# Scores of two heads on the two row halves of the array, from raw Q and K turned once, with VectorE copying the turned last key blocks between its row maxima

## The diff under test

Q and K of a pair are loaded with the two heads side by side (64 + 64 columns) and turned raw, three units per pair in place of five. ScalarE copies each turned unit twice, once rounded and once raw; GpSimd subtracts the two for the remainder. Scores are then three products of 64 contraction rows (rounded x rounded, remainder x rounded, rounded x remainder), head 0 on array rows 0 to 63 and head 1 on rows 64 to 127. Two tiles, one of each head, form a slot; a pair has four slots, the last one with the ninth tile. PSUM holds three score buffers in place of two; the two banks of the turned tiles are given up, and turned tiles, units and sums share the two remaining banks. The fifth key blocks of a slot's tiles are turned into one bank and copied by VectorE in one instruction after the slot's first two maxima; ScalarE copies the other four blocks of each tile. The swap of Q by DMA goes away.

```diff
-    UNITS = 5
+    UNITS = 3
+    SLOTS = 4
+    ROWS = 3
-        rows_ps = top.enter_context(nc.psum_tensor("rows_ps", [P, 2, 2, 512], F32))
-        turn_a = top.enter_context(nc.psum_tensor("turn_a", [P, 512], F32))
-        turn_b = top.enter_context(nc.psum_tensor("turn_b", [P, 512], F32))
+        rows_ps = top.enter_context(nc.psum_tensor("rows_ps", [P, ROWS, 2, 512], F32))
+        work_bank = [bank_c, bank_d]
...
-            def swap_q(d, e):
-                need(sp, qk_copied, 2 * UNITS, d, UNITS * e + REM_UNIT + 1)
-                for a, b in ((0, D), (D, 0)):
-                    sp.dma_start(q_t[a:a + D, e, 1, :, :].bitcast(F32), q_t[b:b + D, e, 0, :, :].bitcast(F32)).then_inc(q_swapped[e], 16)
...
# GpSimd
+            def qk_lo_part(d, e, u):
+                need(pool, raw_copied, 2 * UNITS, d, UNITS * e + u + 1)
...
+                lo(qk_t[(slice(None), e, 1) + at], turned_raw[(slice(None),) + at], qk_t[(slice(None), e, 0) + at], qk_lo)
...
# VectorE
+            def copy_rem(d, s):
+                u = s - 2
+                need(dve, x_summed, 2 * GROUPS, d, summed_before(last_of(u)))
+                need(dve, rem_turned, BODY_SLOTS, d, u + 1)
+                dve.tensor_copy(rem_place(u), rem_as(u, turn_banks(s)[3])).then_inc(rem_copied, 1)
+
+            def slot(d, s):
+                a, last = first_of(s), last_of(s)
+                if slot_lives(d, s - 1):
+                    mask(d, last_of(s - 1))
+                    sum_eps(d, s - 1)
+                    invert(d, s - 1)
+                if slot_lives(d, s):
+                    maximum(d, a)
+                    maximum(d, a + 1)
+                if slot_lives(d, s - 2):
+                    copy_rem(d, s)
+                if slot_lives(d, s):
+                    mask(d, a)
+                    if last > a + 1:
+                        maximum(d, last)
+                        mask(d, a + 1)
...
# ScalarE
+            def unit_hi(d, e, u, bank):
+                need(act, qk_turned, 2 * UNITS, d, UNITS * e + u + 1)
+                need(act, scored, BODY, d, TILES * (e - 1))
+                copy_unit(qk_t[:, e, 0, :, :], u, bank).then_inc(qk_hi, 1)
+
+            def unit_raw(d, e, u, bank):
+                need(act, qk_lo, 2 * UNITS, d, UNITS * (e - 1) + u + 1)
+                copy_unit(turned_raw[:, :, :], u, bank).then_inc(raw_copied, 1)
...
+                if turns:
+                    copy_turned(d, first_of(u), bank_1)
...
+                if later and j >= 2:
+                    unit = Q_UNIT if j == 2 else K_UNIT
+                    unit_hi(d, pair + 1, unit, unit_bank(s - 1, unit))
+                    unit_raw(d, pair + 1, unit, unit_bank(s - 1, unit))
+                if turns:
+                    copy_turned(d, first_of(u) + 1, bank_2)
...
+                if here:
+                    exponential(d, first_of(s))
...
# TensorE
-            def score(d, m):
...
-                need(pe, masked, BODY, d, m - 1)
...
-                        ins = pe.matmul(rows_ps[:, m % 2, a, 0:HS], q_t[:, e, o, head, cols],
-                                        k_t[:, e, head, HS * a:HS * (a + 1)],
+            PARTS = ((0, 0), (1, 0), (0, 1))
+            def score_two(d, s):
+                e, m = s // SLOTS % 2, first_of(s)
+                need(pe, qk_lo, 2 * UNITS, d, UNITS * (s // SLOTS + 1))
+                need(pe, masked, BODY, d, m + 1 - ROWS + 1)
+                at = slice(P * (s % SLOTS), P * (s % SLOTS) + P)
+                for a in range(2):
+                    for i, (x, y) in enumerate(PARTS):
+                        for h in range(2):
+                            rows = slice(D * h, D * h + D)
+                            ins = pe.matmul(rows_ps[:, (m + h) % ROWS, a, 0:HS], qk_t[rows, e, x, 0, at],
+                                            qk_t[rows, e, y, 1, HS * a:HS * (a + 1)],
+                                            start=(i == 0), stop=(i == len(PARTS) - 1))
...
+                first_turn()
+                if j < 2:
+                    second_turn()
+                scores()
+                if j == 2:
+                    unit(REM_UNIT)
+                if j >= 2:
+                    second_turn()
+                if j == 1:
+                    third_turn()
+                rem_turns()
+                if j == 0:
+                    sums(0)
+                elif j == 1:
+                    unit(Q_UNIT)
+                elif j == 2:
+                    unit(K_UNIT)
                 else:
...
+                    sums(1)
```

More of the change, by code:

```diff
@@ L381, in tile_lives, with slot_lives, pair_lives @@
             return lives(d, m, BODY, TILES * PAIRS)
+        def slot_lives(d, s):
+            return lives(d, s, BODY_SLOTS, SLOTS * PAIRS)
+        def pair_lives(d, pair):
+            return lives(d, pair, 2, PAIRS)
         def tile3_lives(d, t):
             return lives(d, t, FULL, TILES3)
[L386 to L396, removed]
-        def summed_before(m):
[L400 to L410, removed]
+        def first_of(s):
+            return TILES * (s // SLOTS) + 2 * (s % SLOTS)
@@ new lines, in last_of, with tiles_of, slot_of, group_of @@
+        def last_of(s):
+            return first_of(s) + (2 if s % SLOTS == SLOTS - 1 else 1)
+        def tiles_of(s):
+            return range(first_of(s), last_of(s) + 1)
+        def slot_of(m):
+            return SLOTS * (m // TILES) + min(m % TILES // 2, SLOTS - 1)
+        def group_of(m):
+            return 0 if m % TILES < 4 else 1
+        def place_of(m):
+            i = m % TILES
+            if i == TILES - 1:
+                return p_t[1][:, :, 0:FULL, 2 * P:WIDE].rearrange("p h b n -> p b h n")
+            at = i // 2 % 2 * P
+            return p_t[group_of(m)][:, i % 2, 0:FULL, at:at + P]
@@ new lines, in turned_as, with banks_of, turn_banks @@
+        def turned_as(m, bank):
+            if m % TILES == TILES - 1:
+                return bank[:, :].rearrange("p (b h n) -> p b h n", b=FULL, h=2)
+            return bank[:, :].rearrange("p (b n) -> p b n", b=FULL)
+        def summed_before(m):
+            return GROUPS * (m // TILES - 1) + group_of(m) + 1 + SUMS_AHEAD
+        def banks_of(s):
+            pair = s // SLOTS
+            return work_bank[pair % 2], work_bank[1 - pair % 2]
+        def turn_banks(s):
+            f, g = banks_of(s)
+            return ((f, g, None, f), (f, g, f, g), (g, f, None, g), (g, f, None, g))[s % SLOTS]
@@ L431, in lo @@
                 pool.tensor_tensor(dst, src, rounded.bitcast(F32), ALU.subtract).then_inc(done, 1)
[L433 to L454, removed]
+            def qk_lo_part(d, e, u):
+                need(pool, raw_copied, 2 * UNITS, d, UNITS * e + u + 1)
+                at = (slice(None), slice(FULL * P, PW)) if u == REM_UNIT else \
+                    (0 if u == Q_UNIT else 1, slice(0, FULL * P))
+                lo(qk_t[(slice(None), e, 1) + at], turned_raw[(slice(None),) + at], qk_t[(slice(None), e, 0) + at], qk_lo)
             def threshold(d, m):
@@ L488, in x0_part @@
                 lo(x_l[:, 0, t, :], x_raw[:, t, :], x_h[:, 0, t, :], x0_lo)
-            def body(d):
[L491 to L509, removed]
@@ L511, in _ @@
-            pool.wait_ge(pads_zeroed, PADS)
[L512 to L516, removed]
+            def slot(d, s):
+                e, j = s // SLOTS + 1, s % SLOTS
+                for n in range(3):
+                    if n < len(tiles_of(s - 1)) and slot_lives(d, s - 1):
+                        normalise(d, tiles_of(s - 1)[n])
+                    if n < len(tiles_of(s)) and slot_lives(d, s):
+                        threshold(d, tiles_of(s)[n])
+                if not pair_lives(d, e):
+                    if s < 0:
+                        x0_part(j)
+                    return
+                if j == 0:
+                    w1_part(d, e, 0)
+                elif j == 1:
+                    w1_part(d, e, 1)
+                    w1_part(d, e, 2)
+                elif not (isinstance(d, int) and d == 0 and e == 0):
+                    if j == 2:
+                        qk_lo_part(d, e, Q_UNIT)
+                    else:
+                        qk_lo_part(d, e, REM_UNIT)
+                        qk_lo_part(d, e, K_UNIT)
@@ L519, in split_x @@
+            def body(d):
+                for s in range(-SLOTS, SLOTS):
+                    slot(d, s)
+            pool.wait_ge(pads_zeroed, PADS)
+            bodies(pool, BODIES1, body)
+            for s in range(-SLOTS, 1):
+                slot(BODIES1, s)
             def split_x(d, e, t):
@@ L704, in body @@
             def body(d):
-                for m in range(BODY):
-                    slot(d, m)
+                for s in range(-SLOTS, SLOTS):
+                    slot(d, s)
             bodies(dve, BODIES1, body)
-            for m in range(TURN_LAG):
-                slot(BODIES1, m)
+            for s in range(-SLOTS, 2):
+                slot(BODIES1, s)
             def step(d, m):
```

(203 more changed lines are left out.)

345 lines of the change are left out of this document (94 added, 251 removed).

## What the kernel has to compute

```python
q, k, v: (4, 8, 576, 64) f32; tau = 0.02; w_in (512, 2048), w_out (2048, 512); w2_in (512, 1024), w2_out (1024, 512)

scores = scale * q @ k.T                                  # scale = 64 ** -0.5
thresh = max(scores, -1) - tau
scores = where(scores >= thresh, scores, -1e9)
attn = exp(scores - max(scores, -1))
attn = attn / (sum(attn, -1) + 1e-9)
x = (attn @ v) with the heads put side by side            # (2304, 512)
h = x @ w_in;  g = where(h >= 1, h, where(h <= -1, 0, (h + 1) ** 2 / 4));  x = g @ w_out
h = x @ w2_in; solu = h * softmax(h); out = layernorm(solu) * g_ln @ w2_out
```

## The kernel as it stood

| what | before |
|---|---|
| median of 3 runs | 980.9 us |
| the profiled execution / its span | 980.26 us / 978.5 us |
| TensorE matmul busy in the span | 951.0 us (97%) |
| VectorE / ScalarE / GpSimd busy | 499.8 / 434.3 / 496.4 us |
| first MLP, 470 to 800 us: TensorE busy | 329.92 of 330.00 us |
| attention, 200 to 300 us: TensorE busy | 97.36 of 100.00 us |
| granted TensorE clock in the attention windows | 1.00 |

### Profiler output for the unedited kernel

One profiled execution on the slowest core, in us unless ns is written; L12 is line 12 of the kernel. 1 busy time (PEld: TensorE's weight loads), 2 busy tenths in 40 slices (PEclk: granted clock), 3 DMA queues, 4 the chain that ended last, 5 costly groups with the idle time before them and its releaser, 6 DMA issues.

```text
span 978.5 us, 19978 instructions
## 1 busy us (share of the span) xinstructions
PE 951.0 (97%) x6400; PEld 826.1 (84%) x6400; DVE 499.8 (51%) x1177; ACT 434.3 (44%) x826; POOL 496.4 (51%) x777
## 2 busy tenths in 40 slices
PE   5999999999999999999999999999999999999998
PEld 4777667776776679999999999999999888888886
DVE  5777787777877735423232322323243644444443
ACT  3767677766776644433232332333233522223321
POOL 6777777777777557633324333333375333333330
PEclk9999999999999999999999999999999999999999
DMA  5434344343442210101000000010024111111101
GB/s 140 106 99 115 109 126 132 91 114 95 139 117 73 74 42 1 50 1 44 7 25 25 25 24 24 24 46 24 0 90 127 36 55 44 43 43 50 47 22 33
DMA packets 62646, 60.67 MB, mean 62 GB/s; under 512 B 13328, under 2 KB 54288, under 8 KB 62608
## 3 DMA queue, kind: packets, MB, share of 16 engines
q1 hardware_dynamic: 51152, 46.02, 17.3%
q10 hardware_dynamic: 11456, 14.16, 4.3%
HBM read 36.18 MB, written 14.16 MB: 51 GB/s over the span
## 4 chain that ended last, share of the span: by engine, by line
PE 92%; issue 3%; DVE 2%; ACT 1%; DMA 0%; POOL 0%; ACTq 0%; DVEq 0%; SPq 0%; POOLq 0%
PE rows_ps L1164 20%; PE rows_ps L1118 10%; PE rows_ps L1220 10%; PE bank_d L1101 8%; PE turn_a L1081 6%; PE turn_a L1184 5%; PE turn_b L1184 5%; PE bank_d L1184 5%; PE bank_c L1184 5%; PE bank_d L1242 5%; PE bank_c L1242 5%; PE bank_c L1069 3%; DVE probs L665 1%; PE turn_b L1086 1%; PE turn_a L1230 1%
## 5 line engine op out<-in xcount | busy, mean ns | idle before, releaser
L431 POOL TENSOR_TENSOR act_l<-gate,act_h 128x288 fp32r<-128x288 f32 x128 | 103.1, 806 | 224.0 <-ACT act_h L944 224.0
L724 DVE TENSOR_TENSOR gate<-rows_ps,half_relu 128x288 f32<-128x288 f32 x128 | 58.7, 458 | 263.3 <-ACT half_relu L940 263.3
L1164 PE MATMUL rows_ps<-x_h,wi_h 128*128 128x288 f32 x512 | 151.7, 296 | 0.0
L1164 PE MATMUL rows_ps<-x_h,wi_l 128*128 128x288 f32 x512 | 151.2, 295 | 0.0
L1164 PE MATMUL rows_ps<-x_l,wi_h 128*128 128x288 f32 x512 | 150.5, 294 | 0.0
L665 DVE SCALAR_TENSOR_TENSOR probs<-rows_ps,thresh,probs 128x576 f32<-128x576 f32 x144 | 117.4, 815 | 47.5 <-ACT probs L853 45.8
L1118 PE MATMUL rows_ps<-k_t,q_t 128*128 128x288 f32 x640 | 124.8, 322 | 14.9 <-DVE probs L665 12.9
L1118 PEld LDWEIGHTS rows_ps<-k_t,q_t 128*128 128x128 f32 x640 | 91.8, 193 | 46.4 <-issue 29.4
L827 ACT ACTIVATE p_t<-turn_a 128x512 f32<-128x512 f32 x144 | 86.3, 599 | 97.3 <-PE turn_a L1081 96.0
L944 ACT ACTIVATE act_h<-gate 128x288 fp32r<-128x288 f32 x128 | 57.2, 447 | 154.0 <-PE bank_d L1184 89.9
L659 DVE TENSOR_REDUCE row_max<-rows_ps 128x1 f32<-128x576 f32 x144 | 108.5, 753 | 21.8 <-PE rows_ps L1118 21.5
(11 more groups left out here) (137 smaller groups left out, 2073.0 us busy)
## 6 DMA issues: line engine op xcount, KB each, us to landing
q_t<-q_t SPq DMA_DIRECT2D x30, 320.0 KB, 4.4
stage<-in_moe_w_in SPq DMA_DIRECT2D x24, 256.0 KB, 3.1
x_raw<-x_scratch SPq DMA_DIRECT2D x8, 576.0 KB, 4.0
x_scratch<-x_sb ACTq DMA_DIRECT2D x8, 576.0 KB, 3.2
q_raw<-in_q SPq DMA_DIRECT2D x16, 256.0 KB, 2.7
k_raw<-in_k SPq DMA_DIRECT2D x16, 256.0 KB, 2.7
v_raw<-in_v SPq DMA_DIRECT2D x16, 256.0 KB, 2.8
wo_raw<-in_moe_w_out SPq DMA_DIRECT2D x8, 512.0 KB, 4.3
```

The source lines that it names most:

```text
L431: pool.tensor_tensor(dst, src, rounded.bitcast(F32), ALU.subtract).then_inc(done, 1)
L1164: ins = pe.matmul(rows_ps[:, 0, m % 2, 0:CH], w[:, t, P * f:P * f + P], x[:, e, t, :], start=(i == 0), stop=(i == len(jobs) - 1))
```

## Measured

Run time went up by 7.8%.

The changed kernel takes 1056.82 us (median of 4 runs, 1055.74 to 1059.47) against 980.92 us: 1.0781 times as long, with a 95% interval of 1.0759 to 1.0803. The change costs 75.9 us. The span of the profiled execution grew from 978.5 to 1054.5 us. The first MLP, which before had the stretch from 470 to 800 us, has 546 to 876 us now, with TensorE busy for 329.93 of 330 us: the 76 us were lost ahead of it, in attention.

What follows compares the result with a forecast made beforehand. The prediction took TensorE to bound attention, with no engine bounding alone afterwards. 2.1 us less a pair times 16 pairs (34 us) and about 4 us at the head, MLPs unchanged, gave 943 us against 980.92, range 912 to 982.

Steps and rivals of the forecast that it cites:

- That TensorE bounds attention before, and has less to do after: Attention: TensorE is busy 97.36 of 100 us and sets the pace; the change takes its work from 19.9 to 16.5 us a pair.
- a pair of half-row scores to run side by side: TensorE's scores in attention: 48 half-row and six full matmuls become 30 steps, about 4.5 us against 6.5 to 7.
- TensorE's work of 16.5 us a pair: Attention: TensorE falls from 19.9 to about 16.5 us a pair, through cheaper scores and ten turns fewer (about 1.1 us).
- The loads of the other engines: Attention, per pair after the change: ScalarE about 16 us, VectorE near 15, GpSimd near 14, level with TensorE.
- I estimate 18.3 us a pair: Attention: uneven slots and waits for shared banks included, a pair takes 18.3 us, 2.1 less, times 16: 34 us saved.
- The way to the other side: Attention: halves do not overlap, TensorE keeps about 19 us, bank waits make 21.3 a pair, near 992 us; slower had 0.18.
- The head: Before the first score at 12.76 us: the splits and the swap go, which saves about 4 us.

## Afterwards

### Why the prediction was wrong

**What was measured, and its main cause.** The kernel got 75.9 us slower. ScalarE empties each turned unit of Q and K twice, rounded and raw, while it lies in one of the only two banks that turned tiles, units and sums have left; TensorE works in order, so it stands still before the turn that wants that bank, and its clock halves in the wait or soon after it. With the second copies (and GpSimd's subtraction, which needs them) left out the kernel took 1005.1 us in place of 1056.8, so 51.7 of the 75.9 us hang on them; TensorE's waits for copies of the units fell from 2.2 to 0.7 us a pair, and the clock was back at 1.00. With the wait merely filled by twelve turns of the identity, all copies kept, it took 1031.9 us: 24.9 us are the clock's. The two overlap, as the copies make the wait that brings the clock down. The sum for a pair closes: a pair took 20.78 us on average before and 25.63 after. TensorE was idle for 0.5 us of it before (97.36% busy) and for 5.3 after (79.14%), 4.8 us more; its work at full clock fell from 20.2 to 18.4 us (84.2% of the 21.79 us that a pair took without the second copies), 1.9 less before rounding; and the half clock adds about 1.9 us (25.63 less the 23.75 that a pair took with the wait filled). 20.78 + 4.8 - 1.9 + 1.9 is 25.6.

**That TensorE bounds attention before, and has less to do after: right.** The forecast took a pair of half-row scores to run side by side, and that held: twelve half-row scores take 0.99 to 1.05 us, 0.085 each, where a full-array matmul of the same 288 columns steps by 0.13 us in the first MLP. The Trainium skill, "TensorE: Matmul & The Clock Gate", Part 3: Packing small matmuls, says that matmuls on different row groups of the array run concurrently; this trace agrees, as twelve steps of 0.13 us would be 1.6 us.

**TensorE's work of 16.5 us a pair: too low by 1.9.** Measured at full clock it is 18.4 us. The forecast took about 2.3 us off the scores and 1.1 off the turns of Q and K, and left the rest as it was. By the starts in the timelines of two pairs at full clock (an estimate), the scores did fall from 6.5 to 4.8 us and the turns of Q and K from 2.3 to 1.4, and the sums from 5.9 to 5.2. But the turns of the tiles rose from 5.2 to 6.8 us: they now stand in short groups with waits behind them, and four turns take 0.66 us where a wait follows, against 0.43 to 0.5 to the next matmul where none does. The forecast also took the shorter of two kinds of pairs, 20.41 us, for all; the mean was 20.78. The loads of the other engines were sized well: 15.5 us for ScalarE (60.66% of 25.63; forecast 16) and 13.7 for GpSimd (forecast 14); VectorE had 16.8 for a forecast 15, which was low, but VectorE was not the limit.

**"I estimate 18.3 us a pair": the step that failed.** This estimate allowed 1.8 us for uneven slots and shared banks on top of 16.5 us of work, and took the full clock as given. TensorE then stood idle for 5.3 us a pair, and the clock fell. Of the 7.3 us between 18.3 and 25.6, the waits make 3.5, the work 1.9 and the clock 1.9. That the units' second copies stand between a turn and the next one that wants the bank was counted as load of ScalarE (16 us of a pair, which would have fitted) and not as time in which a bank is shut: 0.69 us for Q, 0.87 for the last rows, 0.60 for K, each on top of the rounded copy. The banks were the scarce thing: the kernel before had two banks for turned tiles alone, one for the units, and one for the sums.

**The way to the other side, that the halves do not overlap (992 us): wrong mechanism.** They overlap, and the time was still beyond it, as the waits alone, 4.8 us a pair more, cost more than the 1.9 us of work that the change saved.

**The fall of the clock was not in the prediction at all.** The profile before showed 1.00 with TensorE busy for 97.36 of 100 us and no wait over 0.6 us in the middle of the stage; a change that takes work from it and adds waits can lose this. In the kernels that reorder the queues the clock fell further: with the scores of the fourth slot ahead of the turns 1097.6 us at a mean clock of 0.87, with VectorE's copy after the mask 1118.1 us at 0.84.

**VectorE's copy between its maxima** is better there than later: moved behind the first mask it makes the kernel 61.3 us slower, as the shared bank is then freed later. That its present place costs nothing is not shown.

**The head** gained 2.8 us (first score at 9.98 us, not 12.76) for a forecast 4.

**What stays open.** With the units of Q and K left out from the third pair on, neither turned nor copied, the kernel takes 998.0 us, 17 us over before. A pair in the middle of the stage takes 21.03 us there, only 0.25 over before, though TensorE is busy for just 160.6 of 200 us, at full clock. So at most 4 of the 17 us lie in the middle. At the end, ScalarE waits 4.56 us for the first MLP's input with a copy of a turned tile behind it, and TensorE 4.83 us for that copy; how the rest is shared between the start and the end of the stage was not traced. That two banks for turned tiles and sums are too few in the middle is argued from the waits, not shown: three score buffers and the two banks fill the eight, and a version that gives a score buffer's banks back to the turned tiles was not tried. Nor was the second copy told apart from GpSimd's subtraction, for which TensorE had waited some 0.45 us a pair.

### What to carry to other kernels

Cost a PSUM bank like an engine: add up how long each use shuts it, from the first write to the last copy out, and put each in the queue order; a copy that fits into its engine's free time can still stop TensorE. Where a change takes work from a TensorE that was always busy, ask what its clock will do in the waits that appear: a wait of 1.6 us here cost its own length and then half the speed of the matmuls behind it. Moving work in one in-order queue was no gain by itself: four such moves here took 15.8 to 90.2 us more, because the wait moved to another buffer or bank and the clock fell with it.

### What the runs showed of the hardware

- The clock fell to 0.50 in a wait of 1.6 us that followed shorter ones, and stayed there until 235.8 us, with TensorE busy for 6.2 of the 7 us from 229 to 236; in the next pair it was low for about half as long. Filling most of that wait with turns of the identity kept it at 1.00 and made the kernel 24.9 us faster.
- Six copies of 64 columns each on ScalarE took 1.74 us (0.31 us for 64 partitions with a scale, 0.22 for 128 without), almost three times the 0.60 us of one copy of 128x512.
- VectorE's tiny addition to three row sums took 0.66 us on average in the changed kernel, where it runs beside GpSimd's subtraction, and 0.17 us in the run where that subtraction is left out. In one pair it ended at 214.11 us, 0.03 us after the subtraction (212.81 to 214.08). The Trainium skill, "SBUF — State Buffer", Who interferes with whom, says that some VectorE instructions need a port pair that GpSimd shares, and that the one that comes first holds it for its whole instruction; these rows agree.

Groups by shape, the changed kernel from 100 to 400 us, then the run without the second copies and the subtraction from 100 to 300 us:

```profile
L689 DVE TENSOR_SCALAR row_sum_eps<-row_sum 128x3 f32<-128x3 f32 x12 | 7.9, 659 | 0.4
```

```profile
L692 DVE TENSOR_SCALAR row_sum_eps<-row_sum 128x3 f32<-128x3 f32 x10 | 1.7, 170 | 0.3
```
